# First batch: keys turned by TensorE in half-array blocks, row sums folded by GpSimd, last block scaled by VectorE

### What is the reference?

```
k_p, v_p = k, v averaged over 8 positions     # (8, 8, 576, 64) -> (8, 8, 72, 64)
attn = softmax(scale * q @ k_p.T)             # its row sum gets + 1e-9
x = (attn @ v_p), heads side by side          # 4608 x 512
h = x @ w_in                                  # 512 -> 2048
x = where(h > 0, h, exp(min(h, 0)) - 1) @ w_out
h = x @ w2_in
P = a0 + a1*h + a2*h^2 + a3*h^3
Q = 1 + |b0|*|h| + |b1|*h^2
out = (P / (Q + 1e-6)) @ w2_out
```

### What was edited?

All of it concerns the prologue. Keys: VectorE pools four pieces instead of five, and TensorE pools the last; TensorE then spreads the keys over the two halves of the array's columns with products by the identity, in place of a masked copy by GpSimd and full transposes, and ScalarE moves them out in two halves, so that scores can begin on the first half. Row sums of blocks 0 and 1 are folded three times by GpSimd before VectorE's sum; block 2 is scaled by VectorE instead of GpSimd. The first block of queries is loaded from ScalarE's queue, and each pair of value heads in one transfer instead of two. Two query blocks move out through ScalarE. The remainder of weight slice 0 goes to GpSimd, and ScalarE's casts of slices 2 and 3 go behind the casts of x. Values and their remaining rows are split into two steps each (`values_main_*`, `values_rem_*`; same operations, not shown). The dummy transposes are set anew.

```diff
 UP_EARLY = [10, 12]
-BUSY_START = 36
-BUSY_SOFTMAX = 20
-BUSY_BETWEEN = 8
+BUSY_START = 22
+BUSY_SOFTMAX = 4
+BUSY_BETWEEN = 20
 PRE_W = 5
...
+HALF0 = ROWS // 2
...
+    folds = [prob_t[:, i * (ROWS // 2):(i + 1) * (ROWS // 2)] for i in range(2)]
...
 
+    def scaled0(eng, i):
+
+        main, rem = main_rem(probs[i][0:AT, 0:ROWS])
+        inv = row_inv[0:AT, i, :].rearrange("p (h o) -> p h o", o=1)
+        eng.tensor_tensor(prob_s[i][0:AT, 0:H * SMAIN].rearrange("p (h s) -> p h s", h=H),
+                          main, inv.to_broadcast([AT, H, SMAIN]), ALU.mult)
+        hh = H // NR
+        for g in range(NR):
+            turned = prob_s[i][0:AT, H * SMAIN + g * AT:H * SMAIN + (g + 1) * AT]
+            four = rem[:, hh * g:hh * (g + 1), :].rearrange("p (o h) s -> p o h s", o=1)
+            inv4 = row_inv[0:AT, i, hh * g:hh * (g + 1)].rearrange("p (c h o) -> p c h o", c=1, o=1)
+            last = eng.tensor_tensor(turned.rearrange("p (c h s) -> p c h s", c=3, s=SREM),
+                                     four.to_broadcast([AT, 3, hh, SREM]),
+                                     inv4.to_broadcast([AT, 3, hh, SREM]), ALU.mult)
+        return last
...
                 elif j < NC + KT:
-                    for e in range(2):
-                        src = v_heads[one, 2 * (j - NC) + e, 0:SMAIN, :].rearrange("b s n -> (b s) n")
-                        sp.dma_start(dst[e * SMAIN:(e + 1) * SMAIN, :], src).then_inc(landed, 16)
+                    src = v_heads[one, 2 * (j - NC):2 * (j - NC) + 2, 0:SMAIN, :].rearrange("b h s n -> (b h) s n")
+                    sp.dma_start(dst, src).then_inc(landed, 16)
                 else:
                     g = j - NC - KT
...
             for j in range(NPIECE):
                 if j == NC:
-                    for r in range(NAT):
+                    for r in range(1, NAT):
                         sp.dma_start(q_raw0[0:AT, r, :].rearrange("t (h d) -> t h d", d=D),
                                      q[0, :, r * AT:(r + 1) * AT, :].rearrange("h t d -> t h d")
...
+            def keys_spread0(c):
+
+                pe.wait_ge(kv_summed, c + 1)
+                for h in range(H):
+                    lo, hi = max(h * SP, c * P), min((h + 1) * SP, (c + 1) * P)
+                    if lo < hi:
+                        bank, rows = (bank_b, bank_a)[h // (H // 2)], slice(h % 2 * D, h % 2 * D + D)
+                        last = mm(bank[rows, lo % HALF0:lo % HALF0 + hi - lo], k_sum[:, c, :],
+                                  ident[:, lo - c * P:hi - c * P], start=True, stop=True,
+                                  tile_position=(0, h % 2 * D))
+                        if hi in (HALF0, (NC - 1) * P):
+                            last.then_inc(k0_psum, 1)
+
+            def keys_pool0():
+
+                c = NC - 1
+                pe.wait_ge(kv0_in[c], KV_INC[c])
+                col = c * P - HALF0
+                for e in range(POOL):
+                    mm(bank_a[D:P, col:col + LASTROWS], kv_raw0[0:LASTROWS, c, e * D:(e + 1) * D],
+                       ident[0:LASTROWS, 0:LASTROWS], start=(e == 0), stop=(e == POOL - 1), tile_position=(0, D))
 
             def q_transpose0(i):
...
-                pe.wait_ge(qt_done, b * 6 + (r + 1))
-                if i == 0:
+                if pro(b):
+                    pe.wait_ge(q0_done[i], 1)
+                    pe.wait_ge(k2_half, 1)
+                else:
+                    pe.wait_ge(qt_done, steady_no(b, half, i) + 1)
+                if i == 0 and not pro(b):
                     pe.wait_ge(k2_done, b + (half + 1))
-                    if not pro(b):
-                        pe.wait_ge(xa_lo_done, b * 8 + 4 * (half + 1))
+                    pe.wait_ge(xa_lo_done, b * 8 + 4 * (half + 1))
                 elif not pro(b):
...
                     pe.wait_ge(shifted, b * 6 + r)
                 bk_a, bk_b, z = att_set(b, i)
                 for c in range(KT):
                     bank = (bk_b, bk_a)[c // 2]
+                    if pro(b) and c == KT // 2:
+                        last.then_inc(scores_half, 1)
...
+                if f == 0:
+                    pe.wait_ge(w_lo0_done, 1)
+                else:
+                    pe.wait_ge(w_lo_done, f)
...
-                    nc.tensor.transpose(hid[1][:, KT * AT:KT * AT + P], ident[:], ident[:])
-
-
-            pe.wait_ge(masks_step, 6)
-            pe.wait_ge(ident3_done, 1)
-            keep_busy(BUSY_START)
+                    nc.tensor.transpose(bank[:, 0:P], ident[:], ident[:])
+
+
+            pe.wait_ge(masks_step, 3)
+            keep_busy(BUSY_START, hid[1])
             q_transpose0(0)
+            keys_spread0(0)
+            keys_spread0(1)
+            keys_spread0(2)
+            keys_pool0()
+            keys_spread0(3)
             q_transpose0(1)
-            keys_transpose(-1)
             q_transpose0(2)
             for i in range(NAT):
                 scores(-1, 1, i)
-            keep_busy(BUSY_SOFTMAX)
-            pool_values0(0, KT, ident[:], 0)
-            pool_values0(KT, NPT, ident3[0:TR, :], KT * D)
+            keep_busy(BUSY_SOFTMAX, v_psum)
+            pool_values0(0, KT, ident[:], v_psum)
             prob_transpose0(0)
-            keep_busy(BUSY_BETWEEN)
+            pe.wait_ge(ident3_done, 1)
+            pool_values0(KT, NPT, ident3[0:TR, :], v_rem_psum)
             prob_transpose0(1)
-            keep_busy(BUSY_BETWEEN)
             prob_transpose0(2)
-            keep_busy(BUSY_BETWEEN)
+            pe.wait_ge(pt_lo_done, 1)
+            keep_busy(BUSY_BETWEEN, bank_a)
             for m in range(KT):
...
                 nc.scalar.copy(k2[:, 0:(NC - 1) * P], bank_a[:])
                 nc.scalar.copy(k2[:, (NC - 1) * P:], bank_b[:, 0:LASTROWS]).then_inc(k2_done, 1)
 
-            def values_hi(b):
-                act.wait_ge(kv_summed, b * NPIECE + 2 * NPIECE)
-                main, rem = v_pooled(b)
+            def keys_out0(g):
+
+                act.wait_ge(k0_psum, g + 1)
+                bank = (bank_b, bank_a)[g]
+                for e in range(2):
+                    rows = slice(e * D, (e + 1) * D)
+                    src = bank[rows, 0:HALF0].rearrange("p (m x s) -> p m x s", x=2, s=SP)[:, :, e, :]
+                    dst = k2[rows, g * HALF0:(g + 1) * HALF0].rearrange("p (m x s) -> p m x s", x=2, s=SP)
+                    last = nc.scalar.copy(dst[:, :, e, :], src)
+                last.then_inc((k2_half, k2_done)[g], 1)
...
+            act.dma_start(q_raw0[0:AT, 0, :].rearrange("t (h d) -> t h d", d=D),
+                          q[0, :, 0:AT, :].rearrange("h t d -> t h d")).then_inc(q0_in[0], 16)
             nc.scalar.preload_act_table_set("natural_log_exp_and_others")
-            keys_out(-1)
-            for i in range(NAT):
-                att_exponent(-1, 1, i)
+            act.wait_ge(k2_zeroed, 1)
+            q_out0(0)
+            keys_out0(0)
+            keys_out0(1)
+            q_out0(2)
+            att_exponent(-1, 1, 0)
+            att_exponent(-1, 1, 1)
             split_w_hi(0)
-            values_hi(-1)
+            att_exponent(-1, 1, 2)
+            values_main_hi(-1)
             prob_hi(-1, 1, 0)
+            values_rem_hi(-1)
             prob_hi(-1, 1, 1)
             prob_hi(-1, 1, 2)
             split_w_hi(1)
-            for c in range(2, PRE_W - 1):
-                split_w_hi(c)
...
-            for t in range(LAG):
-                exponent(t, t)
-                g_hi(t, t)
+            split_w_hi(2)
+            exponent(0, 0)
+            g_hi(0, 0)
+            split_w_hi(3)
+            exponent(1, 1)
+            g_hi(1, 1)
...
                 for g in range(2):
+                    if pro(b) and g == 1:
+                        dve.wait_ge(scores_psum, n + 1)
                     nc.vector.tensor_reduce(out=row_max[0:AT, z, g * hh:(g + 1) * hh], in_=views[g],
                                             axis=AX.X, op=ALU.max).then_inc(max_done, 1)
...
-                dve.wait_ge(att_exp, n + 1)
-                nc.vector.tensor_reduce(out=row_sum[0:AT, z, :],
-                                        in_=probs[z][0:AT, 0:ROWS].rearrange("p (h s) -> p h s", h=H),
-                                        axis=AX.X, op=ALU.add).then_inc(norm_step, 1)
+                src = probs[z][0:AT, 0:ROWS].rearrange("p (h s) -> p h s", h=H)
+                if pro(b) and i < 2:
+                    dve.wait_ge(sum0_done, 3 * i + 3)
+                    src = folds[i][0:AT, :].rearrange("p (h s) -> p h s", h=H)[:, :, 0:SP // 8]
+                else:
+                    dve.wait_ge(att_exp, n + 1)
+                nc.vector.tensor_reduce(out=row_sum[0:AT, z, :], in_=src, axis=AX.X, op=ALU.add
+                                        ).then_inc(norm_step, 1)
                 dve.wait_ge(norm_step, n * 2 + 1)
                 nc.vector.tensor_scalar_add(row_sum[0:AT, z, :], row_sum[0:AT, z, :], 1e-9).then_inc(norm_step, 1)
                 dve.wait_ge(norm_step, n * 2 + 2)
```

(179 more changed lines are left out.)

### What does the profiler show before the change?

How to read it: one execution, slowest core, us unless ns; L and a number is a source line. 1 busy time by engine, 2 the same in 40 slices (tenths; PEclk the granted TensorE clock), 3 DMA queues, 4 the chain that set the end, 5 groups by cost and what they waited for, 6 DMA issues and landing times. The chain is left out here.

```text
span 1739.1 us, 30328 instructions
## 1 busy us (share of the span) xinstructions
PE 1727.2 (99%) x10434; PEld 1569.5 (90%) x10434; DVE 1139.9 (66%) x1958; ACT 1040.2 (60%) x2009; POOL 534.4 (31%) x532
## 2 busy tenths in 40 slices
PE   8999999999999999999999999999999999999999
PEld 8999999999999999999998778888888888888887
DVE  7865556645565556555536877777777777777776
ACT  4654444454444545445467777777777676767675
POOL 3433333322333333233342323232323232222222
PEclk9999999999999999999999999999999999999999
DMA  8532323223323243232243010101010000101000
GB/s 226 145 86 62 89 65 92 70 70 87 78 67 85 61 93 75 70 85 48 56 147 123 1 49 1 49 1 50 0 36 14 24 24 1 48 0 48 0 25 25
DMA packets 269437, 103.29 MB, mean 59 GB/s; under 512 B 221328, under 2 KB 245904, under 8 KB 269328
## 3 DMA queue, kind: packets, MB, share of 16 engines
q1 hardware_dynamic: 269040, 101.30, 22.6%
q10 hardware_dynamic: 288, 0.52, 0.1%
HBM read 69.64 MB, written 32.15 MB: 59 GB/s over the span
## 5 line engine op out<-in xcount | busy, mean ns | idle before, releaser
L1321 POOL TENSOR_TENSOR ga_lo<-g_a,ga_hi 128x288 fp32r<-128x288 f32 x256 | 218.9, 855 | 599.0 <-ACT ga_hi L809 598.8
L1331 POOL TENSOR_TENSOR gb_lo<-g_b,gb_hi 128x512 fp32r<-128x512 f32 (+1 forms) x145 | 189.2, 1305 | 527.2 <-ACT gb_hi L856 527.2
L1109 DVE SCALAR_TENSOR_TENSOR g_a<-e_a,hid 128x288 f32<-128x288 f32 x256 | 115.8, 452 | 282.6 <-ACT e_a L803 280.2
L568 PE MATMUL hid<-xa_hi,w_hi 128*128 128x288 f32 x960 | 287.4, 299 | 0.0
L568 PE MATMUL hid<-xa_hi,w_lo 128*128 128x288 f32 x960 | 283.1, 295 | 0.0
L568 PE MATMUL hid<-xa_lo,w_hi 128*128 128x288 f32 x960 | 282.7, 294 | 0.0
L596 PE MATMUL acc<-ga_hi,w_hi 128*128 128x288 f32 x1024 | 279.4, 295 | 0.0
L597 PE MATMUL acc<-ga_hi,w_lo 128*128 128x288 f32 x1024 | 279.2, 294 | 0.0
L633 PE MATMUL acc<-w_hi,gb_hi 128*128 128x512 f32 x572 | 227.2, 397 | 2.8 <-ACT gb_hi L856 1.3
L618 PE MATMUL hid<-xb_lo,w_hi 128*128 128x512 f32 x572 | 225.5, 394 | 0.0
L618 PE MATMUL hid<-xb_hi,w_lo 128*128 128x512 f32 x572 | 225.4, 394 | 0.0
(11 more groups left out here) (149 smaller groups left out, 3349.3 us busy)
## 6 DMA issues: line engine op xcount, KB each, us to landing
p_t<-prob_t SPq DMA_DIRECT2D x135, 96.0 KB, 2.2
pt_lo<-p_t SPq DMA_DIRECT2D x45, 288.0 KB, 2.9
x_t<-x_sb SPq DMA_DIRECT2D x64, 144.0 KB, 1.8
xb_lo<-x_t SPq DMA_DIRECT2D x9, 1024.0 KB, 5.1
out<-out_sb SPq DMA_DIRECT2D x34, 256.0 KB, 2.3
q_raw<-in_q SPq DMA_DIRECT2D x240, 36.0 KB, 1.9
kv_raw<-in_k SPq DMA_DIRECT2D x32, 256.0 KB, 3.4
kv_raw<-in_v SPq DMA_DIRECT2D x64, 128.0 KB, 3.9
```

What stands on the lines that cost most here:

```text
L568: last = mm(hid[f % 2][:, 0:UN], w[:, f, c * P:(c + 1) * P], x[half][:, c, :], start=(n == 0), stop=(n == 3 * KT - 1))
L1109: nc.vector.scalar_tensor_tensor(out=g_a[:, f % 2, :], in0=e_a[:, f % 2, :], scalar=-1.0, in1=hid[f % 2][:, 0:UN], op0=ALU.add, op1=ALU.ma ...
L1321: nc.gpsimd.tensor_tensor(ga_lo[:, f % 2, :], g_a[:, f % 2, :], ga_hi[:, f % 2, :].bitcast(F32), ALU.subtract).then_inc(ga_lo_done, 1)
L1331: nc.gpsimd.tensor_tensor(gb_lo[f // 2 % 2][:, f % 2, cs], g_b[:, f % 2, cs], gb_hi[f // 2 % 2][:, f % 2, cs].bitcast(F32), ALU.subtract). ...
```

### How fast was the old version?

| what | us |
|---|---|
| median of 3 runs | 1742.2 |
| lowest and highest | 1740.98, 1742.79 |
| profiled execution, its own time | 1740.86 |
| span of its trace | 1739.1 |
| TensorE busy in the span | 1727.2 (99%) |
| VectorE, ScalarE, GpSimd busy | 1139.9, 1040.2, 534.4 |

### Faster or slower?

The edit cost 1.1% of the run time.

The changed kernel takes 1761.63 us (median of 4, 1761.14 to 1762.39) against 1742.43 beside it: a ratio of 1.0111, interval 1.0099 to 1.0123. It is 19.2 us slower.

A forecast was written before the change was run, and what follows sets the result against it. Bound: TensorE's work, busy 99% of the span, plus the short stretch before it. Starting the product 3.8 us earlier would give 1738.4 us; where the queue sets the pace the gain is some 2.5; predicted 1739.6, range 1737.5 to 1741.6.

The forecast's parts named there:

- merging each pair of value heads into one transfer: SyncE's queue in the first batch: four value transfers fewer, with one query transfer fewer, save 0.5 to 3 us there.
- The early start: First batch, product of probabilities and values: starts near 23.6 instead of 27.44, 3.8 us earlier.
- Its first term, keys and scores sooner ready: First batch: last key piece pooled on TensorE, no mask multiply, scores begun on half the keys; about 2.5 us earlier.
- VectorE's scaling of the third block: First batch: VectorE scales it in about 1 us rather than waiting behind two blocks on GpSimd; its remainders are pushed back.
- The reason for expecting less than the full gain: Near 57.14 ScalarE waits for the next half's transposed probabilities; the gain is the queue's advance plus about 0.4 us slack, some 2.5.
- the queue's advance: SyncE's queue, with probability stores behind all weight loads, moves forward only by the transfers saved in it: 0.5 to 3 us.
- The rival named for slower times: TensorE's idle stretches lower its clock, or first queries delay keys; gain given back at 57 us, 1743.5 us; no separate chance.

### Why was the prediction wrong?

**The measured cause: the merged value transfer.** The prediction named merging each pair of value heads into one transfer as a saving (one query transfer and four value transfers fewer in SyncE's queue, so that the queue moves 0.5 to 3 us forward). It had no term for the time that a merged transfer itself takes, so it put that at no change, without a reason. That is the step that failed, in sign and in size: the merged transfers moved some 50 GB/s, and TensorE waited 16.9 us for the values of the first batch. With this one edit taken back, the changed kernel took 1741.37 us in place of 1761.63; with this one edit put into the kernel before, that took 1763.71 in place of 1741.42. It accounts for the whole loss of 19.2 us.

**What in it is slow is the shape of the source.** The same 256 KB in one transfer to the same 128 partitions, but from 128 rows in line (it leaves out 8 rows of each second head for 8 others), gave 1741.58 us in one execution. The merged one reads 2 heads of 64 rows, and from 15 to 20 us, when nothing but values was in the queue, the sixteen DMA engines were busy for 0.13 of their time and moved 51 GB/s. Two engines of sixteen would be 0.125; so I read it as two engines at work, some 25 GB/s each. That is an estimate: the same share reads up to 1.24 elsewhere (5 to 10 us before), so it does not count engines exactly. The Trainium skill, "DMA: Bandwidth & Descriptors", section "Why a DMA increments its semaphore by 16 and not by 1", has the rule: a transfer goes to the largest number of engines, up to 16, that divides the slowest dimension larger than 1 of both sides. The share of 0.13 agrees with it for 2 rows of heads against 128 partitions. How many engines worked, and which, no run here counts directly.

**Its price has two parts.** In the first batch nothing covers the load: with the first batch split and the later ones merged the kernel took 1748.07 us, 13.6 less than with all merged (12.6 if each is taken against the kernel before as measured beside it). In the later batches TensorE has work of its own, and yet they cost 6.7 us (1748.07 against 1741.37). There VectorE pools the values and waited 41.5 us for them in 14 waits. At TensorE 4.0 us of waits came out of that, for the remainders of x and for `g_a`; the rest of the 6.7 was not followed.

**The early start was mis-sized as well.** Leaving the values aside, the prediction put the start of the product of probabilities and values at 23.6, 3.8 us early. Its first term, keys and scores sooner ready, was to give 2.5 us and gave 2.0 (first row maximum at 10.85 for 12.89); VectorE's scaling of the third block, put at 1 us, took 1.02. But with each value pair loaded in two transfers again, the product started at 29.13, later than the 27.44 of before. Two terms were missing.

One is that the weight remainder moved to GpSimd (2.34 us) stood beside VectorE's short addition of 1e-9 on the path. The addition took 3.06 us and ended with it (22.64 and 22.62); in the changed kernel as predicted it took 1.06 us and ended with it too (36.76 and 36.73). With the remainder moved behind, the addition took 0.34 us and the start was 25.71. The Trainium skill, "SBUF — State Buffer", section "SBUF: two separate sides", says that GpSimd and VectorE (in modes that use two ports, or with two inputs in SBUF) share a pair of ports, which the one that starts first holds for its whole instruction while the other is blocked. The common ends agree with that; why the addition did not go first, though its record begins at 19.58 and GpSimd's at 20.28, no run shows.

The other is the 20 dummy transposes that the change put straight ahead of the product. In the changed kernel, at a granted clock of 1.00, they took 2.35 us and were over (41.49) before the last remainder was there (41.56). With the values split, TensorE had waited 1.96 us for the third block, the granted clock was 0.54 from 25 to 30 us, and they took 4.47 us; the last remainder was there at 27.45 and the product came 1.7 us later. With the weight remainder moved as well, TensorE had waited 0.98 us for the first block, the clock was 0.67 from 20 to 25 us, and they took 3.78 us; the remainder was there at 24.29 and the product came 1.4 us later. (Before, the granted clock was 1.00 in all of the first 30 us; the values between are a mix of the levels 1.2 and 2.4 GHz.) So with the weight remainder moved the chain itself came within 0.7 us of the predicted 23.6; the dummy transposes, run at the lower clock, held the product back.

**The reason for expecting less than the full gain was borne out in kind.** The prediction held that an earlier start is given back where ScalarE waits for the transposed probabilities of the next half. With the values split and the weight remainder moved, the start was 1.7 us early. SyncE's queue stored the probabilities from 46.04 on, 1.1 us earlier than before (47.13); the prediction had put the queue's advance at 0.5 to 3. ScalarE had them back at 56.28, only 0.9 before the 57.14 of the kernel before, after waiting 2.50 us, and TensorE later waited 1.8 us for weight remainders, in place of 0.5. The medians then differ by 1.4 us (1740.7 against 1742.07, ratio 0.9992, interval 0.9983 to 1.0001), where 2.6 was predicted, and even that is not settled as a gain. No run removed this hold-up, so it is read from one trace and not tested by itself.

**The rival named for slower times was the wrong one.** It was the clock or the delayed keys, with the gain given back, at 1743.5 us. The clock did fall during the long idle time, but as a consequence: the kernel before with only the merged transfer, and all its dummy transposes, lost as much (1763.71 against 1741.42). The keys were not late (first row maximum at 10.85). The part of the rival that came true is the smaller one above, 1.4 to 1.7 us at the start of the product once the values were split.

### What carries over to other kernels?

Fewer and larger transfers need not be faster: here merging gave the source an outermost dimension of 2, and the kernel lost 19 us. Read the shape of both sides before counting transfers, and look for a low DMA share with a long issue time in the queue. A transfer that lands beside other work has a price too where an engine that feeds TensorE waits in order for it (6.7 us here). Work handed to an idle engine can lengthen a tiny instruction on the path, here from 0.34 to 3.06 us; moving that work, at the same length, undid it. And filler work that keeps the clock up is only free while it ends before the operands behind it are there.

### What did the runs show that I had not expected?

- One shape of source took the loads from 301 GB/s (5 to 10 us, keys and queries included, with 128 rows in line) to about 50.
- While the slow transfers were queued, SyncE was late in issuing what came behind: four of them took 11.34 us to issue in place of 2.19 with 128 rows in line, and the first weight slice, which does not need the values, was issued at 21.65 in place of 13.23 before the change.
- A VectorE addition on 96 x 8 elements took 3.06 us beside a GpSimd subtraction with the values split (1.06 in the changed kernel, where it began 1.3 us into the subtraction), and 0.17 to 0.49 in the first batch where no subtraction ran beside it.
